# Sorting tokens by expert: two wide comparisons, and the table work moved between engines

### What is the reference?

```python
e_idx = np.argmax(logits, axis=1)
...
for e in range(E):
    mask = e_idx == e
    ...
    h = np.maximum(x[mask] @ w1[e], 0.0)
    out[mask] = gate_w[mask, None] * (h @ w2[e])
...
g = x @ w_gate
silu = g * (1.0 / (1.0 + np.exp(-g)))
return (silu * (x @ w_val)) @ w_out
```

### Which lines change?

- The lanes are compared in two operations of 128 x 12 elements per partition, against a table of lanes that GpSimd writes earlier (`lane_tables`), in place of 24 operations of 128 elements.
- VectorE sums the comparisons into the experts' numbers (`group_e`) and writes them to `tab`; GpSimd did that before. The short chain of group sizes and that of positions are interleaved on VectorE, each with its own semaphore.
- GpSimd's remaining table operations stand behind the first four gathers, and ahead of the fifth.
- `ROWS_FIRST` is 3, not 4.
- VectorE waits for the second gather before it splits the first weights.
- ScalarE takes the exponentials of the second batch one place earlier, and scales two tiles ahead of those of the third.
- TensorE runs transposes of a constant at two more places of the sort (`BUSY`).

```diff
-    BUSY = 28
+    BUSY = (8, 18, 28)
...
-        lo_onehot = halves[:, 0:NT * P].rearrange("p (t l) -> p t l", t=NT)
+        lo_onehot = halves[:, 0:NT * P].rearrange("p (a l t) -> p a l t", a=2, l=P)
+        lane_iota = qk[:, 0, 1, 0:2].rearrange("p b d -> p (b d)").bitcast(F16).rearrange("p (l t) -> p l t", l=P)
...
-        ROWS_FIRST = 4
+        ROWS_FIRST = 3
...
+            def lane_tables():
+                pool.wait_ge(c_prod, B * (NCH - 1))
+                link(nc.gpsimd.tensor_copy(lane_iota[:], lane[:].unsqueeze(2).to_broadcast([P, P, NT // 2])))
...
             decay(23)
+            lane_tables()
             move_state(18)
...
-            pool.wait_ge(s_cmp, 1)
-            link(nc.gpsimd.tensor_tensor(fold[:], group_cmp[:, :, 0:4], group_cmp[:, :, 4:8], ALU.add))
-            link(nc.gpsimd.tensor_tensor(fold[:, :, 0:2], fold[:, :, 0:2], fold[:, :, 2:4], ALU.add))
-            link(nc.gpsimd.tensor_tensor(group_e[:], fold[:, :, 0], fold[:, :, 1], ALU.add))
-            nc.gpsimd.tensor_copy(tab[0:1, 0, 0:MG], group_e[:]).then_inc(s_te, 1)
+            pool.wait_ge(s_te, 1)
+            nc.gpsimd.memset(xg_last[:, 0], 0.0).then_inc(s_x0, 1)
+
+            pool.wait_ge(s_xst, 16 * NT)
+            pool.wait_ge(s_idu, 1)
+            for i in range(TG + 1):
+                if i == TG:
+                    pool.wait_ge(s_x0, 1)
+                rows = P if i < TG else EXTRA
+                pool.indirect_dma_start(x_tile(0, i)[0:rows], None, x_dram[:, :],
+                                        bass.IndirectOffsetOnAxis(sorted_id[0:rows, i:i + 1], 0)).then_inc(s_xf[i], 16)
             link(nc.gpsimd.tensor_scalar(small[:, 1, :], sums[:, 0], float(-GE), None, ALU.mult))
...
             nc.gpsimd.tensor_copy(tab[0:1, 2, 0:1], sums[:, 1, NE - 1:NE]).then_inc(s_tab, 1)
-            nc.gpsimd.memset(xg_last[:, 0], 0.0).then_inc(s_x0, 1)
-
-            pool.wait_ge(s_xst, 16 * NT)
-            pool.wait_ge(s_idu, 1)
-            for i in range(TG + 1):
...
             pool.indirect_dma_start(xg_last[:, 1], None, x_dram[:, :],
                                     bass.IndirectOffsetOnAxis(sorted_id[:, TG:TG + 1], 0)).then_inc(s_x3, 16)
...
+            nc.vector.tensor_reduce(group_e[:], group_cmp[:], AX.X, ALU.add).then_inc(s_size, 1)
...
+            nc.vector.tensor_copy(tab[0:1, 0, 0:MG], group_e[:]).then_inc(s_te, 1)
+            nc.vector.tensor_tensor(hi_onehot, pos_hi[:].unsqueeze(1).to_broadcast([P, NT, NT]), tile_iota[:],
+                                    ALU.is_equal).then_inc(s_pos, 1)
+            dve.wait_ge(s_pos, 5)
+            halves_lo = pos_lo[:].rearrange("p (a t) -> p a t", a=2)
+            nc.vector.tensor_tensor(lo_onehot[:, 0], halves_lo[:, 0].unsqueeze(1).to_broadcast([P, P, NT // 2]), lane_iota[:],
+                                    ALU.is_equal).then_inc(s_lo, 1)
...
-            for t in range(NT):
-                nc.vector.tensor_scalar(lo_onehot[:, t], lane[:], pos_lo[:, t:t + 1], None, ALU.is_equal).then_inc(s_lo, 1)
+            nc.vector.tensor_tensor(lo_onehot[:, 1], halves_lo[:, 1].unsqueeze(1).to_broadcast([P, P, NT // 2]), lane_iota[:],
+                                    ALU.is_equal).then_inc(s_lo, 1)
...
+            dve.wait_ge(s_xf[1], 16)
             for w in range(AHEAD):
                 expert_low(w)
...
             take_yT(22)
+            exp_batch(1)
             rows(22)
-            exp_batch(1)
...
-            exps(*BATCHES[2], s_shift, s_exp, 3)
             for t in range(BATCHES[1][0], NT):
+                if t == BATCHES[1][0] + 2:
+                    exps(*BATCHES[2], s_shift, s_exp, 3)
...
-            act_e.wait_ge(s_tab, 1)
             for i in range(TG + 1):
                 act_e.wait_ge(s_xf[i], 16)
...
+            act_e.wait_ge(s_tab, 1)
             for t in range(NG - 1):
                 group(t)
...
+            def constant_products(count):
+                for i in range(count):
+                    nc.tensor.transpose(psum[:, 5, 0:P], ident[:], ident[:])
+            constant_products(BUSY[0])
             pe.wait_ge(s_oh, 3)
...
+            constant_products(BUSY[1])
             pe.wait_ge(s_hi, 1)
             for t in range(NT):
-                pe.wait_ge(s_lo, t + 1)
-                last = nc.tensor.matmul(psum[:, 1, ID_AT:ID_AT + NT], lo_onehot[:, t], hi_id[:, :, t], start=t == 0, stop=t == NT - 1)
+                a, i = divmod(t, NT // 2)
+                pe.wait_ge(s_lo, a + 1)
+                last = nc.tensor.matmul(psum[:, 1, ID_AT:ID_AT + NT], lo_onehot[:, a, :, i], hi_id[:, :, t], start=t == 0, stop=t == NT - 1)
             last.then_inc(s_ids, 1)
-            for i in range(BUSY):
-                nc.tensor.transpose(psum[:, 5, 0:P], ident[:], ident[:])
+            constant_products(BUSY[2])
```

More of the change, by code:

```diff
@@ L184, in build @@
         pos_hi = ph("pos_hi", [P, NT], F16)
-        pos_lo = ph("pos_lo", [P, NT])
+        pos_lo = ph("pos_lo", [P, NT], F16)
         em8 = ph("em8", [P, NE])
@@ L286, in build @@
         s_tot = sem("totals_in_psum")
-        s_cmp = sem("groups_compared")
+        s_size = sem("group_sizes_step")
+        s_pos = sem("positions_step")
         f_last = sem("step_last_logits_in_psum")
@@ L1377, in _ @@
             nc.vector.tensor_tensor(part[:, 0:LAST, 0:NE], onehot[:, 0:LAST], first, ALU.mult)
[L1378 to L1381, removed]
+            nc.vector.tensor_tensor(small[:, 0, :], cum[0:1, 1:NE + 1], cum[0:1, 0:NE], ALU.subtract).then_inc(s_size, 1)
@@ new lines, in _ @@
+            dve.wait_ge(s_size, 1)
+            nc.vector.tensor_scalar(sums[:, 0], small[:, 0, :], 1.0 / GE, (GE - 1) / 2 / GE, ALU.mult, ALU.add
+                                    ).then_inc(s_size, 1)
+            dve.wait_ge(s_cnt, 3)
+            at = psum[:, 1, LAST * NE:NT * NE].rearrange("p (t e) -> p t e", e=NE)
+            nc.vector.tensor_tensor(part[:, LAST:NT, 0:NE], at, onehot[:, LAST:NT], ALU.mult).then_inc(s_pos, 1)
+            dve.wait_ge(s_size, 2)
+            nc.vector.tensor_scalar(sums[:, 0], sums[:, 0], ROUND, -ROUND, ALU.add, ALU.add).then_inc(s_size, 1)
@@ new lines, in _ @@
+            dve.wait_ge(s_pos, 1)
+            nc.vector.tensor_reduce(pos[:, 0], part[:], AX.X, ALU.add).then_inc(s_pos, 1)
+            dve.wait_ge(s_size, 3)
+            nc.vector.tensor_tensor_scan(sums[:, 1], ones[0:1, 0:NE], sums[:, 0], 0.0, ALU.mult, ALU.add
+                                         ).then_inc(s_size, 1)
+            dve.wait_ge(s_pos, 2)
+            nc.vector.tensor_scalar(pos[:, 1], pos[:, 0], 1.0 / P, 0.5 / P - 0.5, ALU.mult, ALU.add).then_inc(s_pos, 1)
+            dve.wait_ge(s_size, 4)
@@ new lines, in _ @@
+            dve.wait_ge(s_pos, 3)
+            nc.vector.tensor_scalar(pos_hi[:], pos[:, 1], ROUND, -ROUND, ALU.add, ALU.add).then_inc(s_pos, 1)
+            dve.wait_ge(s_size, 5)
+            nc.vector.tensor_reduce(group_e[:], group_cmp[:], AX.X, ALU.add).then_inc(s_size, 1)
+            dve.wait_ge(s_pos, 4)
+            nc.vector.scalar_tensor_tensor(pos_lo[:], pos_hi[:], -float(P), pos[:, 0], ALU.mult, ALU.add).then_inc(s_pos, 1)
+            dve.wait_ge(s_size, 6)
+            nc.vector.tensor_copy(tab[0:1, 0, 0:MG], group_e[:]).then_inc(s_te, 1)
@@ new lines, in _ @@
+            nc.vector.tensor_tensor(hi_onehot, pos_hi[:].unsqueeze(1).to_broadcast([P, NT, NT]), tile_iota[:],
[4 more added lines that the diff above has]
+                                    ALU.is_equal).then_inc(s_lo, 1)
+            dve.wait_ge(s_pos, 6)
@@ L1393, in _ @@
             nc.vector.tensor_tensor(hi_id, hi_onehot, id_mid[:].unsqueeze(1).to_broadcast([P, NT, NT]), ALU.mult
                                     ).then_inc(s_hi, 1)
-            link(nc.vector.scalar_tensor_tensor(pos_lo[:], pos_hi[:], -float(P), pos[:, 0], ALU.mult, ALU.add))
-            for t in range(NT):
-                nc.vector.tensor_scalar(lo_onehot[:, t], lane[:], pos_lo[:, t:t + 1], None, ALU.is_equal).then_inc(s_lo, 1)
+            nc.vector.tensor_tensor(lo_onehot[:, 1], halves_lo[:, 1].unsqueeze(1).to_broadcast([P, P, NT // 2]), lane_iota[:],
+                                    ALU.is_equal).then_inc(s_lo, 1)
```

### What does the profiler show before the change?

How to read it: one execution, slowest core, us unless ns; L and a number is a source line. 1 busy time by engine, 2 the same in 40 slices (tenths; PEclk the granted TensorE clock), 3 DMA queues, 4 the chain that set the end, 5 groups by cost and what they waited for, 6 DMA issues and landing times.

```text
span 959.7 us, 15391 instructions
## 1 busy us (share of the span) xinstructions
PE 918.5 (96%) x6014; PEld 878.1 (91%) x6014; DVE 560.0 (58%) x968; ACT 372.6 (39%) x537; POOL 177.9 (19%) x207
## 2 busy tenths in 40 slices
PE   1999999999799999999999999999999999999996
PEld 0678988889689999999999999999999999999996
DVE  7998967865636666666554445444444444445443
ACT  8999889765524444445421111111111111111111
POOL 7144363255551210100000010101001010010101
PEclk9799999999799999999999999999999999999999
DMA  7444414401569777766410000101000010000000
GB/s 255 116 130 106 110 58 126 106 22 59 198 228 351 229 249 250 242 198 177 151 53 1 25 25 1 50 1 39 11 26 25 1 50 1 26 25 1 25 1 26
DMA packets 68661, 90.56 MB, mean 94 GB/s; under 512 B 26575, under 2 KB 55519, under 8 KB 68580
## 3 DMA queue, kind: packets, MB, share of 16 engines
q1 hardware_dynamic: 57444, 62.91, 21.8%
q0 software_dynamic: 4288, 14.18, 4.1%
q10 hardware_dynamic: 6848, 12.39, 3.8%
HBM read 69.72 MB, written 19.72 MB: 93 GB/s over the span
## 4 chain that ended last, share of the span: by engine, by line
PE 89%; DVE 5%; issue 2%; DMA 2%; POOL 1%; ACT 1%; SPq 0%; POOLq 0%; DVEq 0%; ACTq 0%
PE psum L2416 32%; PE psum L2430 16%; PE psum L2368 10%; PE psum L2381 10%; PE psum L1981 4%; PE psum L1972 4%; PE psum L1998 2%; PE psum L2017 2%; PE psum L1960 2%; PE psum L2020 2%; PE psum L1940 2%; PE psum L1951 1%; PE psum L2338 1%; DVE arena L980 1%; DVE guard L907 1%
## 5 line engine op out<-in xcount | busy, mean ns | idle before, releaser
L2416 PE MATMUL psum<-xT_parts,w_parts 128*128 128x384 f32 x1728 | 318.4, 337 | 0.0
L2416 PEld LDWEIGHTS psum<-xT_parts,w_parts 128*128 128x128 f32 x1728 | 304.0, 188 | 0.0
L1477 DVE TENSOR_TENSOR group_work<-group_work,psum 128x384 f32<-128x384 f32 (+1 forms) x98 | 53.5, 546 | 232.5 <-ACT group_work L1909 232.5
L1909 ACT ACTIVATE group_work<-psum 128x384 f32<-128x384 f32 x96 | 47.1, 491 | 361.8 <-PE psum L2416 356.2
L2430 PE MATMUL psum<-w_parts,act_parts 128*128 128x384 f32 x864 | 168.4, 339 | 0.9 <-DVE act_parts L1483 0.9
L2430 PEld LDWEIGHTS psum<-w_parts,act_parts 128*128 128x128 f32 x864 | 152.4, 188 | 3.9 <-DVE act_parts L1483 3.9
L657 POOL DMA_INDIRECT out<-group_work,sorted_id x24 | 23.5, 977 | 531.7 <-ACT group_work L1928 526.8
L2368 PE MATMUL psum<-xT_parts,expert_parts 128*128 128x400 f32 x576 | 117.2, 348 | 1.6 <-DVE expert_parts L1418 1.2
L2381 PE MATMUL psum<-act_parts,expert_parts 128*128 128x400 f32 x576 | 114.9, 344 | 0.0
L2368 PEld LDWEIGHTS psum<-xT_parts,expert_parts 128*128 128x128 f32 x576 | 103.7, 188 | 2.1 <-DVE expert_parts L1418 1.3
L2381 PEld LDWEIGHTS psum<-act_parts,expert_parts 128*128 128x128 f32 x576 | 104.8, 188 | 0.2
(11 more groups left out here) (201 smaller groups left out, 1031.9 us busy)
## 6 DMA issues: line engine op xcount, KB each, us to landing
group_work<-in_w_pieces SPq DMA_DIRECT2D x64, 384.0 KB, 4.0
yT_scratch<-group_work ACTq DMA_DIRECT2D x8, 600.0 KB, 5.7
arena<-in_q_rows SPq DMA_DIRECT2D x24, 192.0 KB, 3.4
arena<-in_k_rows SPq DMA_DIRECT2D x24, 192.0 KB, 4.2
arena<-in_v_rows SPq DMA_DIRECT2D x24, 192.0 KB, 3.3
x_scratch<-x_all SPq DMA_DIRECT2D x24, 192.0 KB, 1.9
group_work<-yT_scratch SPq DMA_DIRECT2D x8, 576.0 KB, 3.9
xs_scratch<-group_work POOLq DMA_DIRECT2D x7, 576.0 KB, 5.2
```

The source lines that it names most:

```text
L1477: link(nc.vector.tensor_tensor(s, s, psum[:, w % 2, rows], ALU.mult))
L2416: last = nc.tensor.matmul(psum[:, b, 0:GW], wt[:, i, k, f * P:(f + 1) * P], x_p[:, j, g % 2, k, 0:GW], start=(k == n == 0), stop=(k == KC ...
```

### What were the times without the change?

| what | before |
|---|---|
| time, median of 3 | 962.76 us |
| the profiled execution's own time | 961.49 us |
| its span in the profile | 959.7 us |
| TensorE matmuls busy | 918.5 us (96%) |
| VectorE busy | 560.0 us (58%) |
| ScalarE busy | 372.6 us (39%) |
| GpSimd busy | 177.9 us (19%) |
| TensorE busy, 250 to 270 us of the span | 1.92, 2.16, 4.67 and 3.71 us in each 5 us |
| TensorE clock granted there, of full speed | 0.77, 0.50, 0.50 and 0.86 |

### Did it help?

New time over old: 1.0094, so slower.

| what | before | after |
|---|---|---|
| time, median | 962.53 us | 971.96 us |
| runs | 961.8 to 963.3 | 970.24 to 972.62 |
| ratio, 95% interval | | 1.0094 (1.0082 to 1.0106) |
| the profiled execution's own time | 961.49 us | 972.62 us |
| its span | 959.7 us | 970.9 us |

The change makes the kernel 9.4 us slower. The two profiled executions differ by more, 11.1 us: the one before lies 1.0 us under its median, the one after 0.7 us above.

What follows compares the result with a forecast made beforehand. TensorE was taken to set the pace of almost the whole span; 4.0 us for a step plus 1.0 us for the later release, less some tenths, gave plus 4.4 us: 967.2 us, between 963.6 and 969.4.

Steps and rivals of the forecast that it cites:

- one step more: First expert group: with ROWS_FIRST at 3 TensorE starts step 4 where step 5 started before, costing one step, 3.99 us.
- the later release: GpSimd's table operations, 3.7 us, between fourth and fifth gather, less the sort's 2.7 us, release the second group's rows 1.0 us later.
- quieter transfers: Transfers in the first expert group: quieter ones take some tenths of a us off the loss of about 5 us.
- The sort comes 2.7 us earlier: Sort: comparisons save about 1.9 us, chains and exponentials 1.5 us, leftover products cost 0.7 us; first gather 2.7 us earlier.
- The other two terms: Sort: interleaved short chains and earlier exponentials gain 1.5 us; twelve position products after the last comparison cost some 0.7 us.
- The other side: Step 4's weights land in time, gathers and stores run quicker, sort's 2.7 us reach the end: 960.1 us; faster 0.16.

### Why was the prediction wrong in size, and right in direction?

The main cause of the loss: TensorE runs out of weights in the first expert group, whose eight steps need a block of weights each. With `ROWS_FIRST` at 3 the block of step 4 (counted from 0) is queued behind the second group's rows, and GpSimd's table operations between the gathers release those rows later; TensorE idles for 9.57 us ahead of step 4 and then does most of it at half clock, in 6.40 us. Alone on the old kernel, `ROWS_FIRST` at 3 made it 6.2 us slower (968.16 against 961.92 us), and the tables behind the gathers made it 4.8 us slower (966.72 us). With both taken out of the change it took 962.47 us against 963.13 us, ratio 0.9994 (0.9982 to 1.0007). So these two parts carry the loss, and each costs by itself. Which of the two weighs more is not settled, their intervals overlap (0.46% to 0.79% and 0.31% to 0.64% on the old kernel, where the whole change has 0.82% to 1.06%).

The forecast was 967.2 us, slower, in a range from 963.6 to 969.4 us; 971.96 us was measured. By the rows of the two profiled executions, less a start that was 2.0 us late in the one after, the loss is 9.3 us: 6.4 us for one step more and 2.9 us for the later release. The forecast had 4.0 and 1.0 us for these, less 0.6 us for quieter transfers.

- *The sort comes 2.7 us earlier.* Right: 3.1 us from the last router products to the first gather (11.05 against 14.13 us). The wide comparisons took 0.94 us each, not the 1.2 us estimated from the smaller one. The other two terms, 1.5 us gained on the chains ahead and 0.7 us lost on products left over, had no row behind them in the forecast; they came to 1.4 and 0.75 us.
- *Step 4 starts where step 5 started, so one step more is lost, at 3.99 us.* The mechanism was right; the size failed, and this is the first of the two terms that were too small. The price of a step was read where TensorE had waited only 1.25 us and the clock was full. After 9.57 us without work the granted clock was 0.50, and the step took 6.40 us: what the long wait does to the clock was left out of the sum. With 80 products of a constant put into the gap the clock stayed full, the step took 3.84 us and the kernel 969.02 us. So about 2.7 us of the 9.4 us is the clock.
- *The tables move the release by 3.7 us, which less the sort's gain leaves 1.0 us.* Too small as well, the second term that failed: it came to 2.9 us. The tables took 4.1 us between the gathers; with them moved alone on the old kernel it was 3.0 us. Here VectorE's split of the first weights ran beside them (0.75 us for an operation that took 0.19 us beside an idle VectorE), because the change also makes VectorE wait for the second gather: the split began at 267.41 us, where it began at 263.07 us before. No run took that wait out alone. The store of the sorted rows took 4.83 us in place of 3.42 us. The block was queued 4.97 us later in the profiled execution, of which 2.0 us is the late start.
- *Quieter transfers give some tenths back.* Wrong: the store was slower, by 1.4 us. Why is open. The store took 4.8 to 4.9 us in all three kernels with the new sort and the tables behind the gathers, and 3.4 to 3.7 us in the others.
- *The other side, that the block of step 4 lands before TensorE needs it.* It landed at 291.44 us, when TensorE had been idle for 7.7 us.

The two parts also share the price of the clock: either alone makes TensorE wait for over 4 us in all, and after either wait the step ran slow (6.54 us with the tables alone left in, 5.40 us with `ROWS_FIRST` at 3 alone left in). Putting `ROWS_FIRST` back gave 0.42%, the tables 0.24% (within the noise), both together 1.00%; that this is more than the sum lies at the edge of the intervals.

Why did the sort's 3 us not show up once both were out? By its rows, that kernel had the ids 2.9 us earlier after the last router products than the old one, and lost more than that on the way to step 5. The first gather began 2.7 us after the ids were ready, not 0.9 us, since with the tables ahead of the gathers they share time with the wide comparisons: the first table operation took 2.47 us, where it took 0.56 us in the old sort. From the gather to the queueing of the block it took 1.0 us more, 0.8 us of it in SyncE's second load of rows (1.17 against 0.35 us), and the block took 5.80 us to land, against 4.66 us; why these two were slower is open. TensorE would not have been ready either. The 28 transposes that keep it busy after the sort ended at 263.3 us, not 267.6 us, it then waited 3.22 us for the first rows, and the granted clock was 0.50 from 270 to 275 us, where it was 1.00 before. It was done with step 4 at 288.3 us, so step 5 could have begun hardly earlier than the 288.39 us of the old kernel.

The Trainium skill, on the page "SBUF — State Buffer", section "Who interferes with whom", says that a VectorE instruction with two SBUF inputs contends with a GpSimd instruction that reads SBUF, and not with one that only writes it. The traces agree: the new comparisons read two tables, the old ones read one and a scalar, and GpSimd's memset beside the new ones took 0.42 us as against 0.41 us before.

### What carries over to other kernels?

Before a wait is moved one place ahead in a queue, look at what stands behind it: here a load of weights stood behind a load of rows that wait for a store, and the number of blocks queued ahead of it was what kept TensorE fed. Price an extra wait of TensorE with the clock after it, not with a step taken at full clock. Work that an idle helper engine does for nothing has a price as soon as it is put between two instructions of a chain, and another when the main vector engine reads two tables beside it.

### What did the runs show of the hardware?

- An operation of eight numbers on GpSimd took 2.47 us beside four VectorE operations in a row with two SBUF inputs each, and ended 0.10 us after the last of them (2.49 us in another run). Beside an idle VectorE it took 0.23 us.
- Idle gaps of 1.25 and 1.53 us ahead of a step left the granted clock at 1.00. After gaps of 4.2 to 9.6 us, and after two short ones with 0.7 us of transposes between them (2.67 and 2.04 us, or 2.07 and 2.92 us), the granted clock was 0.50 to 0.70 from 290 to 295 us and the next step's first nine products took 3.07 to 3.37 us in place of 1.9 us.
